# Turning normalised attention rows on VectorE instead of TensorE, in a fused attention and MLP kernel

**Trace summary.** How to read it: one execution, slowest core, us unless ns; L and a number is a source line. 1 busy time by engine, 2 the same in 40 slices (tenths; PEclk the granted TensorE clock), 3 DMA queues, 4 the chain that set the end, 5 groups by cost and what they waited for, 6 DMA issues and landing times. The chain is left out here.

```text
span 1351.3 us, 22832 instructions
## 1 busy us (share of the span) xinstructions
PE 1318.9 (98%) x7725; PEld 1085.4 (80%) x7725; DVE 790.2 (58%) x1612; ACT 547.1 (40%) x1088; POOL 490.2 (36%) x587
## 2 busy tenths in 40 slices
PE   5999999999999999999999999999999999999997
PEld 4888888788888888888888788877887888788886
DVE  3465664574663654655745736456666666676665
ACT  3453333233333333333333333343444455455543
POOL 2743232132132232232222325305555555555551
PEclk9999999999999999999999999999999999999999
DMA  8744657656656657566554666967994114751270
GB/s 233 191 113 152 201 130 203 186 144 197 195 139 205 184 137 227 175 152 203 172 157 138 170 153 225 240 221 229 321 351 151 49 47 166 282 185 48 82 259 21
DMA packets 225248, 237.62 MB, mean 176 GB/s; under 512 B 100574, under 2 KB 143486, under 8 KB 225154
## 3 DMA queue, kind: packets, MB, share of 16 engines
q1 hardware_dynamic: 173474, 210.67, 51.4%
q0 software_dynamic: 9472, 19.96, 4.8%
q10 hardware_dynamic: 42208, 5.79, 2.6%
HBM read 148.07 MB, written 89.30 MB: 176 GB/s over the span
## 5 line engine op out<-in xcount | busy, mean ns | idle before, releaser
L702 POOL TENSOR_TENSOR stage<-stage,stage_hi 128x512 f32<-128x512 f32 x128 | 166.2, 1299 | 528.5 <-ACT stage_hi L1168 528.5
L1528 DVE TENSOR_TENSOR g_sb<-g_sb 128x512 f32<-128x512 f32 x144 | 103.4, 718 | 310.3 <-ACT g_hi L1224 310.3
L1222 ACT ACTIVATE g_sb<-ps_h 128x512 f32<-128x512 f32 x144 | 86.0, 597 | 387.5 <-DVE g_lo L1532 214.4
L851 PE MATMUL ps_y<-g_hi,weights 128*128 128x512 f32 x576 | 228.2, 396 | 0.0
L851 PE MATMUL ps_h<-xT_hi,weights 128*128 128x512 f32 (+1 forms) x580 | 226.6, 391 | 0.0
L853 PE MATMUL ps_h<-xT_hi,weights 128*128 128x512 f32 (+1 forms) x580 | 225.3, 388 | 0.0
L852 PE MATMUL ps_h<-xT_lo,weights 128*128 128x512 f32 (+1 forms) x580 | 225.2, 388 | 0.0
L852 PE MATMUL ps_y<-g_lo,weights 128*128 128x512 f32 x576 | 224.4, 390 | 0.0
L853 PE MATMUL ps_y<-g_hi,weights 128*128 128x512 f32 x576 | 224.4, 390 | 0.0
L1252 ACT ACTIVATE kv_sb<-ps_h 32x256 f32<-32x256 f32 x384 | 143.9, 375 | 123.4 <-PE ps_h L1023 112.0
L1023 PE MATMUL ps_y<-weights,xT_hi 128*128 128x512 f32 x656 | 177.1, 392 | 1.6 <-DMA weights<-w_lo 0.9
(11 more groups left out here) (265 smaller groups left out, 1623.7 us busy)
## 6 DMA issues: line engine op xcount, KB each, us to landing
stage<-in_moe_w SPq DMA_DIRECT2D x128, 256.0 KB, 2.9
w_hi<-stage_hi SPq DMA_DIRECT2D x128, 256.0 KB, 2.7
w_lo<-stage SPq DMA_DIRECT2D x128, 256.0 KB, 3.3
weights<-w_hi SPq DMA_DIRECT2D x32, 1024.0 KB, 7.1
weights<-w_lo SPq DMA_DIRECT2D x32, 1024.0 KB, 7.0
rows<-y_sb SPq DMA_DIRECT2D x36, 256.0 KB, 7.8
k_sb<-in_k SPq DMA_DIRECT2D x28, 160.0 KB, 3.5
v_sb<-in_v SPq DMA_DIRECT2D x28, 160.0 KB, 3.4
```

The costliest lines, as they stand in the source:

```text
L702: pool.tensor_tensor(stage[n % 2][:, :], stage[n % 2][:, :], stage_hi[n % 2][:, :].bitcast(F32), ALU.subtract).then_inc(split_lo, 1)
L851: pe.matmul(out_ap, lhs[0], rhs[0], start=start, stop=False)
L1222: act.activation(g_sb[:, :], ps_h[c % 2][:, 0:GROUP], ACT.Relu).then_inc(h_read, 1)
L1528: dve.tensor_tensor(g_sb[:, :], g_sb[:, :], g_sb[:, :], ALU.mult).then_inc(g_done, 1)
```

**Starting point.**

- median of 3 runs: 1352.6 us (1350.57 to 1355.83)
- the profiled execution: 1353.07 us, span 1351.3 us
- PE busy: 1318.9 us, 98% of the span
- DVE busy: 790.2 us, 58%
- ACT busy: 547.1 us, 40%
- POOL busy: 490.2 us, 36%
- mean granted TensorE clock: 0.994

**Task.**

```python
kv = np.einsum('bhsd,bhse->bhde', k, v)            # 8 batches, 8 heads, 576 tokens, 64
out = np.einsum('bhsd,bhde->bhse', q, kv)
rms = np.sqrt(np.mean(out * out, axis=-1, keepdims=True) + 1e-06)
x = (out / rms * g_norm).transpose(0, 2, 1, 3).reshape(4608, 512)
h = np.maximum(x @ w_in, 0.0)                      # 512 -> 2048
x = (h * h) @ w_out                                # 2048 -> 512
logits = x @ w_gate + modality_bias[modality_id]   # 8 experts
e_idx = argmax(logits); gate_w = softmax(logits)[e_idx]
for e in range(8):
    h = np.maximum(x[e_idx == e] @ w1[e], 0.0)     # 512 -> 1024
    out[e_idx == e] = gate_w[e_idx == e] * (h @ w2[e])
```

**Change tried.** Each tile's normalisation becomes 16 VectorE operations of 32 partitions by 128 values. Each moves one 32-token quarter of a tile, for one 32-wide part of each chunk of x, to the partition quadrant in which it has to stand once turned. One block transpose of VectorE then turns the tile, in SBUF. TensorE's turns of groups 1 to 8 are gone; group 0 keeps its own. The scaling by `g_col`, and the low part, read SBUF where they read PSUM. The places in the lists are spread anew: normalising, turning and the low part are now steps of single tiles.

```diff
     ROUTE = [...
-             (17, "scale", 0), (18, "scale", 1), (19, "scale", 2), (20, "scale", 3)]
+             (15, "scale", 0), (20, "scale", 1), (24, "scale", 2), (28, "scale", 3)]
     ATTEND = [(5, "kv", 0), (5, "kv", 1), (10, "kv", 2), (10, "kv", 3),
-              (8, "qT", 0), (12, "qT", 1), (14, "pair", 0), (16, "norm", 0), (18, "xT", 0), (18, "xT", 1),
-              (16, "qT", 2), (20, "qT", 3), (22, "pair", 1), (24, "norm", 1), (26, "xT", 2), (26, "xT", 3)]
+              (8, "qT", 0), (12, "qT", 1), (14, "pair", 0), (16, "norm", 0), (17, "xT", 0), (18, "norm", 1), (19, "low", 0),
+              (19, "xT", 1), (20, "qT", 2), (20, "qT", 3), (21, "low", 1),
+              (22, "pair", 1), (24, "norm", 2), (25, "xT", 2), (26, "norm", 3), (27, "low", 2), (28, "xT", 3), (30, "low", 3)]
...
+        turned_of = [tile_T_flat, xn[:, :]]
...
-            KV_AT, ROWS_AT = (0, 0, 3, 3), 11
+            KV_AT, ROWS_AT = (0, 0, 3, 3), 14
...
# TensorE, heads of the second pair
-                    pe.wait_ge(x_lo_done, a.count(TILES, 2))
+                    pe.wait_ge(xn_done, a.count(TILES, 2))
...
-            def transpose_x(a, t):
-                pe.wait_ge(xn_done, a.count(TILES, t - t % 2 + 2))
-                for k_ in range(KC):
-                    last = pe.transpose(x_in(t)[:, k_ // 2, k_ % 2, :], xn_of[t][:, k_ * P:(k_ + 1) * P], ident[:, :])
-                last.then_inc(xT_ps, 1)
...
# ScalarE, "xT"
-                    act.wait_ge(xT_ps, a.count(TILES, n - n % 2 + 2))
-                    act.activation(by_bank(xT[a.c % 2][0][:, :, n * P:(n + 1) * P]), x_in(n), ACT.Copy,
+                    act.wait_ge(xT_done, a.count(TILES, n + 1))
+                    act.activation(xT[a.c % 2][0][:, :, n * P:(n + 1) * P], chunks(turned_of[n % 2]), ACT.Copy,
                                    scale=g_col[:, 0:1]).then_inc(x_hi_done, 1)
...
# VectorE
+            def normalise_moved(s):
+
+                moved = xn_of[s].rearrange("p (k a x) -> p k a x", k=KC, a=4)
+                roots = norm[:, 0, s * H:(s + 1) * H].rearrange("p (k b) -> p k b", b=2)
+                for a_ in range(4):
+                    tokens = slice(a_ * QUAD, (a_ + 1) * QUAD)
+                    for d in range(4):
+                        last = dve.tensor_tensor(
+                            moved[d * QUAD:(d + 1) * QUAD, :, a_, :],
+                            heads_in(ps_ab, s)[tokens, :, d // 2, d % 2 * QUAD:(d % 2 + 1) * QUAD],
+                            roots[tokens, :, d // 2].unsqueeze(2).to_broadcast([QUAD, HP, QUAD]), ALU.mult)
+                last.then_inc(xn_done, 1)
...
                 elif what == "norm":
-                    for s in range(2):
-                        normalise(xn_of[s], heads_in(ps_ab, s), norm[:, 0, s * H:(s + 1) * H])
+                    normalise_moved(n % 2)
                 elif what == "xT":
-                    dve.wait_ge(x_hi_done, a.count(TILES, n - n % 2 + 2))
-                    hi, lo = (by_bank(x[:, :, n * P:(n + 1) * P]) for x in xT[a.c % 2])
-                    dve.scalar_tensor_tensor(lo, x_in(n), g_col[:, 0:1], hi.bitcast(F32), ALU.mult,
+                    dve.wait_ge(xn_done, a.count(TILES, n + 1))
+                    dve.wait_ge(xT_done, a.count(TILES, n))
+                    dve.transpose(turned_of[n % 2], xn_of[n]).then_inc(xT_done, 1)
+                elif what == "low":
+                    dve.wait_ge(x_hi_done, a.count(TILES, n + 1))
+                    hi, lo = (x[:, :, n * P:(n + 1) * P] for x in xT[a.c % 2])
+                    dve.scalar_tensor_tensor(lo, chunks(turned_of[n % 2]), g_col[:, 0:1], hi.bitcast(F32), ALU.mult,
                                              ALU.subtract).then_inc(x_lo_done, 1)
```

More of the change, by code:

```diff
@@ L264, in heads_in @@
             return banks[:, :].rearrange("p (b s k e) -> p s k b e", b=2, s=2, k=HP)[:, t % 2, :, :, :]
-        def x_in(t):
-            return ps_ab[:, :].rearrange("p (b s j t) -> p s b j t", b=2, s=2, j=2)[:, t % 2, :, :, :]
         def by_pair(ap):
             return ap.rearrange("p (k b e) -> p k b e", k=HP, b=2)
-        def by_bank(ap):
-            return ap.rearrange("p (b j) t -> p b j t", b=2)
         xn_of = [xn[:, :], kv_flat[:, D:2 * D]] * 2
+        turned_of = [tile_T_flat, xn[:, :]]
         ps_logits, ps_prefix, ps_gate = (
@@ L329, in routed_mlp_program @@
         weights_in = [[sem(f"weights_in{n}_{piece}") for piece in range(8)] for n in range(2)]
-        kv_ps, qT_ps, heads_ps, xT_ps, h_ps, y_ps, yT_ps, prefix_ps, hT_done, counts_ps, ids_ps = (
-            sem(x) for x in ("kv_ps", "qT_ps", "heads_ps", "xT_ps", "h_ps", "y_ps", "yT_ps",
+        kv_ps, qT_ps, heads_ps, xT_done, h_ps, y_ps, yT_ps, prefix_ps, hT_done, counts_ps, ids_ps = (
+            sem(x) for x in ("kv_ps", "qT_ps", "heads_ps", "xT_done", "h_ps", "y_ps", "yT_ps",
                              "prefix_ps", "hT_done", "counts_ps", "ids_ps"))
@@ L605, in _ @@
                                 12: [(0, 5), (1, 2)], 13: [(1, 3)], 14: [(0, 6)], 15: [(0, 7)]}
-            KV_AT, ROWS_AT = (0, 0, 3, 3), 11
-            sp.wait_ge(xT_ps, TILES)
+            KV_AT, ROWS_AT = (0, 0, 3, 3), 14
+            sp.wait_ge(xT_done, TILES)
             for hp in range(2):
@@ L744, in find_early_rows @@
                 pool.wait_ge(rows_out, 64 * (GROUPS - 2))
-                pool.wait_ge(xT_ps, ROWS)
+                pool.wait_ge(x_lo_done, ROWS)
             def number_slots():
@@ L959, in other @@
                     heads(a, n, route)
-                elif what == "xT":
-                    transpose_x(a, n)
                 elif what == "strips":
@@ L994, in _ @@
                 pe.wait_ge(xn_done, t + 1)
-                transpose_tile(ps_xT_first[t], xn_first[t], xT_ps)
+                transpose_tile(ps_xT_first[t], xn_first[t], xT_done)
             pe.wait_ge(made, MADE)
@@ L1172, in other @@
                     act.wait_ge(heads_ps, a.count(TILES, 2 * n + 2))
-                    act.wait_ge(xT_ps, a.count(TILES, 2 * n))
+                    act.wait_ge(x_lo_done, a.count(TILES, 2 * n))
                     for t in (2 * n, 2 * n + 1):
@@ L1208, in _ @@
             for t in range(TILES):
-                act.wait_ge(xT_ps, t + 1)
+                act.wait_ge(xT_done, t + 1)
                 act.activation(xT[0][0][:, :, t * P:(t + 1) * P], chunks(ps_xT_first[t][:, :]), ACT.Copy,
@@ L1343, in other @@
                     dve.wait_ge(q_in[n == 2], q_loaded(a, n))
+                    dve.wait_ge(heads_ps, a.count(TILES, n - 1))
                     if n % 2 == 0:
-                        dve.wait_ge(heads_ps, a.count(TILES, n - 1))
+                        dve.wait_ge(x_lo_done, a.count(TILES, n - 1))
                     else:
-                        dve.wait_ge(xT_ps, a.count(TILES, n - 1))
+                        dve.wait_ge(xT_done, a.count(TILES, n - 1))
                     dve.transpose(qT_sb[n % 2].rearrange("p k t -> p (k t)"), q_blocks[n]).then_inc(qT_done, 1)
```

**After the run.** New time over old: 1.105, so slower.

The kernel after takes 1494.7 us (median of 4 runs, 1492.3 to 1498.1), the one before 1352.1 us in the same runs. The ratio is 1.105, with a 95% interval of 1.103 to 1.107: the change makes the kernel 143 us slower.

The account below looks back on a forecast made before the run. TensorE bounds the dense stage at 5.44 us a chunk, but VectorE's moves make it wait: 11 us lost against 2.4 gained, 8.5 us a group, 64 us over seven and a half groups, giving 1418 us (1380 to 1450).

Parts of the forecast that it names:

- the mechanism: Dense stage, chunks 8 to 14: VectorE falls behind by up to two chunks, so TensorE waits; 11 us lost a group.
- the sum: Dense stage, per group: 11 us of TensorE waits against 2.4 gained, 8.5 us lost; over seven and a half groups 64 us.
- VectorE's time for seven chunks: Chunks 7 to 13: listed work of 5.1, 5.3, 5.9, 2.5, 4.5, 5.9 and 5.3 us, plus 2.7 us a chunk.
- the gain from the turns: TensorE, dense stage: 16 turns a group removed give back 2.4 us a group, 19 us over eight groups.
- the moves' price: VectorE, dense stage: small moves take 291 ns each and hardly overlap, so sixteen a tile cost about 4.65 us.
- the wait for q: TensorE, chunk 11: waits about 6 us a group for the turned q before the second pair of heads.
- the size of the backlog: VectorE, dense stage: falls behind by up to two chunks, against TensorE's 5.44 us a chunk.
- the rest of the cycle: VectorE, each chunk: 2.1 us from g_lo to the next squaring plus squaring's 0.6 us, 2.7 us besides the lists' work.
- The gain that was counted: TensorE, dense stage: the removed turns save 2.4 us a group, 19 us over eight groups.
- The strongest other side: VectorE: moves overlap at 0.20 us each, backlog stays within slack, about 1340 us; faster by over 0.5% given 0.07.

**Why the prediction was right in its direction and wrong in its size.**

The forecast was 1418 us (1380 to 1450), slower by 65 us; the kernel took 1494.7 us, slower by 143. The direction and the mechanism (VectorE falls behind in the second half of a group, and TensorE waits for it) held, the size did not. Three terms of the sum failed: lines of the diff that it put at nothing, VectorE's time for seven chunks, and the gain from the turns.

**The main cause.** Turning x on VectorE needs 16 small moves a tile, and they stand in a ring that paces the dense stage: ReLU, squaring, `g_lo`, next ReLU. They take 4.79 us a tile where one scaling took 0.60. With that one scaling put back in place of the moves, and nothing else (its output isn't the reference's), the dense stage ended 104 us earlier, at 930.8 us instead of 1034.5. It is the ring and not VectorE's time as such that makes a large part of this: with every operation kept, but `g_lo` written before the chunk's other work, the kernel took 1430.5 us instead of 1494.7. VectorE is busy for only 63% of the span.

**Right: the moves' price.** The prediction took 0.29 us a move and 4.65 us a tile from the expert stage's moves; 0.30 and 4.79 were measured.

**Right: the wait for q.** It said that TensorE would wait about 6 us a group before the second pair of heads; in group 4 it waited 6.55 us, and 50.0 us in all in eight waits. For `g_lo` it said about 5 us a group; 52.6 us in all were measured, and 34.4 with the store and the scalings at their old places. That these come so near is in part luck: VectorE's chunks took longer than counted, which makes the waits longer, and TensorE's matmuls were slower than counted, which makes them shorter.

**Wrong, left out: the late store of the rows.** The prediction worked with the attention's moves and gave no price to the diff's other lines, which spread the gate scalings to chunk 14 and move the store of the rows from chunk 11 to 14. Put back alone in the kernel after, these lines took it from 1494.7 to 1460.3 us; put alone into the kernel before, they took it from 1353 to 1386 us. So 33 or 34 us of the 143 have nothing to do with who turns x. In the trace the copies of y at a group's end wait for the store, 55.3 us in all on ScalarE, and the loads of the next k and v are issued behind it.

**Wrong: the size of the backlog.** With the store and the gate scalings at their old places the dense stage still ends 109 us later than before, against 64 forecast for the whole. The prediction took 34.5 us for what the lists put into chunks 7 to 13 (the sum of 5.1, 5.3, 5.9, 2.5, 4.5, 5.9 and 5.3) and 2.7 us a chunk for the rest of the cycle, 53.4 us for the seven. Measured, in the mean of the eight groups, were 37.5 and 57.0 us in that kernel. The kernel before takes 42.7 us for the same chunks, so a group lost 14.4 us there, where 53.4 would have meant 10.7; over eight groups the difference is 29 us.

Where the 3 us of work come from shows in group 4 of the kernel after. The times between the squaring's 0.6 us and `g_lo` were 4.6, 6.5, 5.6, 3.1, 6.5, 6.2 and 5.6 us there, 38.1 in all. In chunk 8 a gate scaling took 1.8 us instead of 0.6. In chunk 11 finding the roots was counted as 4.5 us, and 6.5 passed: one low part of x (0.7 us) stands before it, and then VectorE waited 1.2 us for ScalarE's squares:

```profile
563.47 0.74 DVE L1365 SCALAR_TENSOR_TENSOR xT_lo<-xn,g_col,xT_hi 128x512 fp32r<-128x512 f32 x1
564.30 0.60 ACT L1162 ACTIVATE xn<-ps_ab 128x512 f32<-128x512 f32 x1 [1.48 <-DVE xT_lo L1365]
565.42 0.69 DVE L1354 TENSOR_REDUCE norm<-xn 128x8 f32<-128x512 f32 x1 [1.21 <-ACT kv_sb L1162]
```

ScalarE writes the squares of the second pair into `xn`, which since the change holds the turned tile 1 until its low part is written. So this wait comes from the shared buffer and not from the backlog: with one scaling in place of the moves VectorE waits 11.9 us in all for the squares, exactly as with them; in the kernel before it is 4.4 us. The prediction also read the lists wrongly, as the description of the kernel above does: on VectorE and ScalarE chunk c does the places 2c-1 and 2c, not 2c and 2c+1. That put much of the work one chunk too early; at the prediction's own prices the right reading gives 0.6 us less for the seven chunks, so it doesn't explain the shortfall.

**Wrong: the gain from the turns.** The prediction took 2.4 us a group off for them. TensorE's turns stand in the very chunks that VectorE paces, so their end shortens nothing there: the 14.4 us are already net of them. The rest of a group got only 0.8 us shorter. That makes 13.6 us a group, 109 over eight, where the prediction had 8.5 and counted seven and a half groups.

**Wrong, left out: the slower matmuls.** The sum priced each wait by its length. After waits TensorE ran at a granted clock of 0.50 (1.2 GHz), and its matmuls started 0.43 us apart instead of 0.23. In all it was busy for 53 us more than the kernel before without its turns (1352.8 against 1318.9 less 19.5). This is not 53 us of cost: filling the wait for q with matmuls kept 2.4 GHz behind it, and the kernel took 1494.6 us, against 1494.7 without them, because VectorE paced that stretch. What the slow matmuls at a group's end cost, where TensorE's own work ends last, wasn't separated.

**The gain that was counted.** The 19 us of turns are really gone from TensorE's work, but no kernel kept them. The one with buffers of its own for q and for the second pair, and with a single copy a tile in place of the moves, ended the dense stage at 890.6 us, against 889.8 before. Its output isn't the reference's; it is a bound for what faster moves could bring in that kernel.

**The account of the dense stage.** Of the 145 us, 36 are the places of the scalings and the store (1034.5 less 998.8) and 89 the moves (998.8 less 909.4, both with the old places). The remaining 20 go to what else the change does, the chain of single tiles with buffers shared by q and x, beyond the turns it saves. That last part follows from the differences, and of its causes only the wait of 1.2 us a group for the squares was seen singly; it was tested only together with a copy on ScalarE, where other buffers and places brought the end from 909.4 to 890.6 us. The shares hang on the order in which they are taken: with the new places the moves cost 104 us (1034.5 less 930.8), and without the moves the places cost 21 (930.8 less 909.4).

**The strongest other side** was that the moves would overlap at 0.20 us each. They did not: 16 of them took 4.79 us, 0.30 us each.

**What to carry to other kernels.**

An engine that is busy for 60% of the time can still have no room: look for the ring that passes through it once a stage, here ReLU to `g_lo` to ReLU, and count everything that stands inside it, plus the fixed part of the ring. Write the result that others wait for first and do the other work behind it; in the kernel that had a backlog this alone gave back 64 us, in the one that had none nothing. And price every line of a diff: a store moved three chunks later, with the scalings that it waits for, cost 34 us beside a change about something else. And a gain in a stretch that another engine paces is no gain: 2.4 us a group of TensorE's work went without a trace.
